# Weights of layer 2 taken over in 14 slots in place of 9, and the third y bank drained one slot earlier

## The chip, the cores and the metric

The kernel runs on one core of one Trainium2 chip. The metric is the device time of one execution in microseconds. The engines are TensorE (PE: matmuls; PEld: its weight loads), VectorE (DVE), ScalarE (ACT), GpSimd (POOL) and SyncE (SP), which here only issues DMAs.

## The reference

```python
sig = 1.0 / (1.0 + np.exp(-f_logit))
f = lower_bound + (1.0 - lower_bound) * sig
for t in range(6080):                     # 2 batches, 256 channels
    h = f[:, t] * h + (1.0 - f[:, t]) * x[:, t]
    y[:, t] = h
x = y.reshape(12160, 256)
h = x @ w_in                              # layer 1: 256 x 2048
x = (h - np.tanh(h)) @ w_out              #          2048 x 256
h = x @ w_in2                             # layer 2, the same sizes
out = np.maximum(0.01 * h, h) @ w_out2
```

## The kernel before, in words

The two layers run one after the other, each in 12 tiles of tokens of both batches: tiles s = 0 to 11 are layer 1, 12 to 23 are layer 2. A tile has 512 columns per batch, the first of each layer (0 and 12) 448. LAST is 11, SWITCH is 12. In a tile, 8 slots g run over the 8 groups of hidden channels. A slot computes a 2 x 2 arrangement of products with seven block products in place of eight (the sums T1 to T4 of inputs and S1 to S4 of weights are Strassen-like), and every product is made of three matmuls, since each factor is split into a rounded high part and a low rest (x_hi and x_lo, wi_hi and wi_lo, g_hi and g_lo, wo_hi and wo_lo). Seven products and eight output pairs make 45 matmuls a slot.

TensorE's order is written out by hand in its slot (L313): the product W11, then output pairs of the slot before, y(C11,0), y(C11,1), y(C22,0); the product S2 with T2; W12 with X21 into p_ps; y(C22,1), y(C21,0); S3 with T3; S1 with T1 into q_ps; y(C21,1), y(C12,0); W22 with T4; S4 with X22 into q_ps; y(C12,1). With 45 equal steps the third output pair begins 9 matmuls after the slot's start, T3's product 24, X22's 39. Four of the products add into one bank of x_ps, the chain. Between them ScalarE copies the chain to part (copy_chain, L502), and each next product of the chain waits for that copy. In the first slot of a tile the outputs still belong to the tile before. In slot 1 the first outputs of the new tile clear the four banks of y_ps, so each of them waits for the drain of its bank (L308).

ScalarE (slot, L554) does, a slot: three copy_chain; in layer 1 the tanh of the four blocks (bend, L532; in layer 2 one leak, L545); the rounding of the four blocks (round_g, L539), that of C12 in the slot after; in slot 7 and slot 0 the roundings of the next tile's inputs (x_round, L500), in slots 1 to 4 of tiles 0 to 10 the tanh and the scaling of the scan's gate (L433, L439), and the drains of the y banks (drain, L547): two in slot 0, two in slot 1. VectorE (slot, L779) adds p_ps and q_ps (add_c11 L732, add_c22 L739, add_c12 L745), makes g (make_g, L758; layer 2 L769, L761), subtracts for the low parts (split_g, L775; x_split, L725), runs the scan (L671, L685), and makes the sums of the next tile's inputs in slots 5 and 6 (L699, L706, L713). TensorE's last product of a slot, S4 with X22, waits for add_c22.

Each group's weights for layer 2 take the place of layer 1's once layer 1 is through with them: SP loads them to a stage of two buffers (load_wi, load_wo), GpSimd forms the four sums of w_in (sum_weights), ScalarE rounds (wi_round L456, wo_round L462), GpSimd subtracts for the low part (wi_split L891, wo_split L898), and the end of that frees the stage for the load after the next. In the kernel before, w_in is rounded in slots 1 to 7 of tile 11 and slot 0 of tile 12, w_out in slots 2 to 7 of tile 11 and slots 0 and 1 of tile 12. Group j of w_in must be there at slot j of tile 12, w_out one slot later.

Of the kernel before, what the change touches and what calls it, by code (L numbers as in the profile page):

```python
# [9 lines left out]
GROUPS = 8  # L10
# [24 lines left out]
def gated_scan_ffn_kernel(  # L35
# [16 lines left out]
    END = 2 * TILES - 1  # L52
    SWITCH = TILES


    def width(s):
        return W_FIRST if isinstance(s, int) and s % TILES == 0 else BANK
# [6 lines left out]
    with ExitStack() as ctx:  # L64
# [81 lines left out]
        def _(sp):  # L146
# [9 lines left out]
            def load_wo(n):  # L156
                g = n % GROUPS
                if n >= 2:
                    sp.wait_ge(wo_ready, n - 1)
                sp.dma_start(  # L160
                    wo_stage[:, n % 2, :], (w_out1, w_out2)[n // GROUPS][:, g * 4 * P:(g + 1) * 4 * P]
                ).then_inc(wo_in[n % 2], 16)
# [21 lines left out]
            def load_raw(s):  # L184
                t = s - SWITCH
                W = width(s)
                sp.wait_ge(x_ready, 7 * s)
                for b in range(2):
                    at = tokens(t, b)
                    sp.dma_start(  # L190
                        raw[:, b::2, :W], y1[:, :, bass.ds(at, W)].rearrange("k p s -> p k s")
                    ).then_inc(raw_in, 16)

            def store(s, layer, b):
                t = s if layer == 1 else s - SWITCH
                W = width(s)
                at = tokens(t, b)
                to = y1 if layer == 1 else out
                sp.wait_ge(y_drained, 4 * s + 2 * b + 2)
                sp.dma_start(  # L200
                    to[:, :, bass.ds(at, W)].rearrange("k p s -> p k s"), y_out[:, b, :, :W]
                ).then_inc(y_stored, 16)
# [48 lines left out]
            load_raw(LAST + 1)  # L251
            store(LAST - 1, 1, 0)
            store(LAST - 1, 1, 1)
            for n in range(10, 16):
                load_wi(n)
                load_wo(n)
            store(LAST, 1, 0)
            store(LAST, 1, 1)
            sp.wait_ge(y_stored, 32 * TILES)
            load_raw(SWITCH + 1)  # L260
            load_raw(SWITCH + 2)
            store(SWITCH, 2, 0)
            store(SWITCH, 2, 1)
# [151 lines left out]
        def _(act):  # L415
# [138 lines left out]
            def slot(s, g, layer, scans, preps):  # L554
                q = 8 * s + g
                W = width(s)
                par = g % 2
                first = isinstance(s, int) and s == 0
                if g == 1 and not first:
                    drain(s - 1, 1, 0)  # L560
                begins = first and g == 0
                if not begins:
                    copy_chain(q, par, 0, W)
                if g == 1 and not first:
                    drain(s - 1, 1, 1)
                if not begins:
                    if g == 0:
                        round_g(s - 1, 7, C12, width(s - 1))
                    else:
                        round_g(s, g - 1, C12, W)  # L570
                if g == 0 and not first:
                    x_round(s, T1)
                    x_round(s, T4)
                if g == 7 and preps:
                    x_round(s + 1, X11)
                if scans and g in (1, 2, 3, 4):
                    squash(s + 1, g - 1)
                    forget_gate(s + 1, g - 1)
                if not begins:
                    copy_chain(q, par, 1, W)  # L580
                if g == 0 and not first:
                    x_round(s, X22)
                if g == 7 and preps:
                    x_round(s + 1, T2)
                    x_round(s + 1, X21)
                if first and g + 1 < GROUPS:
                    wi_round(g + 1)
                if isinstance(s, int) and s == LAST and g >= 1:
                    wi_round(GROUPS + g - 1)
                if isinstance(s, int) and s == SWITCH and g == 0:  # L590
                    wi_round(2 * GROUPS - 1)
                if layer == 1:
                    bend(s, g, C11, W)
                if not begins:
                    copy_chain(q, par, 2, W)
                round_g(s, g, C11, W)
                if first:
                    wo_round(g)
                if isinstance(s, int) and s == LAST and g >= 2:
                    wo_round(GROUPS + g - 2)  # L600
                if isinstance(s, int) and s == SWITCH and g <= 1:
                    wo_round(2 * GROUPS - 2 + g)
                if g == 7 and preps:
                    x_round(s + 1, T3)
                if layer == 1:
                    bend(s, g, C22, W)
                if g == 0 and not first:
                    drain(s - 1, 0, 0)
                    drain(s - 1, 0, 1)
                if layer == 1:  # L610
                    bend(s, g, C21, W)
                else:
                    leak(s, g, W)
                round_g(s, g, C22, W)
                round_g(s, g, C21, W)
                if layer == 1:
                    bend(s, g, C12, W)
# [248 lines left out]
        @block.gpsimd  # L866
        def _(pool):
            def sum_weights(n):
                st = wi_stage[:, n % 2, :, :]
                pool.wait_ge(wi_in[n % 2], 16 * (n // 2 + 1))  # L870
                nc.gpsimd.tensor_tensor(st[:, 4, :], st[:, 0, :], st[:, 1, :], ALU.add).then_inc(s1_ready, 1)
                nc.gpsimd.tensor_tensor(st[:, 6, :], st[:, 2, :], st[:, 0, :], ALU.subtract)
                pool.wait_ge(s1_ready, n + 1)
                nc.gpsimd.tensor_tensor(st[:, 5, :], st[:, 4, :], st[:, 2, :], ALU.subtract).then_inc(s2_ready, 1)
                pool.wait_ge(s2_ready, n + 1)
                nc.gpsimd.tensor_tensor(st[:, 7, :], st[:, 3, :], st[:, 5, :], ALU.subtract).then_inc(sums_w_ready, 1)

            def first_wi_split():
                pool.wait_ge(first_wi_hi_ready, 1)
                nc.gpsimd.tensor_tensor(  # L880
                    wi_lo[:, 0, W22:S1, :], wi_stage[:, 0, 1:4, :], wi_hi[:, 0, W22:S1, :].bitcast(F32), ALU.subtract
                ).then_inc(first_wi_ready, 1)
                pool.wait_ge(wi_hi_ready, 1)
                nc.gpsimd.tensor_tensor(
                    wi_lo[:, 0, S1:, :], wi_stage[:, 0, 4:8, :], wi_hi[:, 0, S1:, :].bitcast(F32), ALU.subtract
                ).then_inc(wi_ready, 1)

            def wi_split(n):
                g = n % GROUPS
                pool.wait_ge(wi_hi_ready, n + 1)  # L890
                nc.gpsimd.tensor_tensor(  # L891
                    wi_lo[:, g, :, :], wi_stage[:, n % 2, 1:8, :], wi_hi[:, g, :, :].bitcast(F32), ALU.subtract
                ).then_inc(wi_ready, 1)

            def wo_split(n):
                g = n % GROUPS
                pool.wait_ge(wo_hi_ready, n + 1)
                nc.gpsimd.tensor_tensor(  # L898
                    wo_lo[:, g, :, :, :].rearrange("p f k n -> p (f k n)"), wo_stage[:, n % 2, :],
                    wo_hi[:, g, :, :, :].rearrange("p f k n -> p (f k n)").bitcast(F32), ALU.subtract,  # L900
                ).then_inc(wo_ready, 1)

            def slot(s, g):
                if s == 0:
                    if g + 2 < GROUPS:
                        sum_weights(g + 2)
                    if g + 1 < GROUPS:
                        wi_split(g + 1)
                    wo_split(g)
                if s == LAST and g >= 1:  # L910
                    wi_split(GROUPS + g - 1)
                if s == LAST and g >= 2:
                    wo_split(GROUPS + g - 2)
                if s == SWITCH and g == 0:
                    wi_split(2 * GROUPS - 1)
                    wo_split(2 * GROUPS - 2)
                if s == SWITCH and g == 1:
                    wo_split(2 * GROUPS - 1)
                if s == LAST:
                    sum_weights(GROUPS + g)  # L920

            def tile(s):
                for g in range(GROUPS):
                    slot(s, g)

            nc.gpsimd.memset(zeros[:, :], 0.0).then_inc(zeros_ready, 1)
            sum_weights(0)
            first_wi_split()
            sum_weights(1)
            tile(0)  # L930
            tile(LAST)
            tile(SWITCH)
# [35 lines left out]
```

## Time and profile before

| | us |
|---|---|
| median of 3 runs | 2009.64 |
| lowest, highest | 2007.34, 2010.16 |
| profiled execution, its own time | 2009.86 |
| span of that profile | 2007.9 |

The profile has a page of sums, timelines, waits, and sums over chosen windows. Times in it are from the span's start. In a timeline a row says start, duration, engine, line and operation, what is written and read, and in brackets how long the engine was idle before and what ended that. Matmuls are pipelined: each shows 0.39 us at 512 columns while one starts every 0.227 us. A slot starts with its first matmul into x_ps. Loop tiles have the same lines for every iteration.

### The profile page before, as it was taken

Reading aid. Unit: us, or ns where it says so; the run is one execution under the profiler, and the core shown is the slowest. Engines: PE = TensorE matmul, PEld = TensorE weight load, DVE = VectorE, ACT = ScalarE, POOL = GpSimd, SP = SyncE. Lnnn points to the kernel's source line nnn. Section 1 sums busy time; section 2 is a strip of 40 time slices with the busy share of each in tenths; the row PEclk is TensorE's granted clock in tenths of the full one; section 3 lists DMA queues with packets and bytes.
Section 4 is the critical chain, followed back from the end, with each engine's and each line's share of the span. In section 5 each row is a group of like instructions: output and inputs, shape, how many; then the busy total and the mean of one; then the engine's idle time right before and its main releaser. Section 6 shows DMA issues by size and latency. Waiting matters only on the chain.

```text
span 2007.9 us, 28460 instructions
## 1 busy us (share of the span) xinstructions
PE 1975.6 (98%) x8699; PEld 1626.0 (81%) x8700; DVE 1614.2 (80%) x2463; ACT 1264.3 (63%) x2217; POOL 108.5 (5%) x102
## 2 busy tenths in 40 slices
PE   8899999999999999999999999999999999999999
PEld 5678888888888888888779888888888888888887
DVE  7888888888888888888887787787777877778776
ACT  6677777877777777777665554554555545555454
POOL 5500000000000000000530000000000000000000
PEclk9999999999999999999999999999999999999999
DMA  3210101101001011011110110100101101011000
GB/s 115 69 40 22 64 32 31 52 14 59 32 30 52 30 44 42 21 63 44 42 58 1 40 43 1 42 15 27 42 0 42 42 0 42 0 42 42 0 21 21
DMA packets 38215, 71.13 MB, mean 35 GB/s; under 512 B 3360, under 2 KB 5920, under 8 KB 38176
## 3 DMA queue, kind: packets, MB, share of 16 engines
q1 hardware_dynamic: 38176, 70.66, 10.4%
q8 instruction: 18, 0.29, 0.1%
q14 instruction: 21, 0.17, 0.0%
HBM read 45.75 MB, written 24.90 MB: 35 GB/s over the span
## 4 chain that ended last, share of the span: by engine, by line
PE 84%; DVE 8%; ACT 3%; issue 2%; POOL 1%; DMA 1%; SPq 0%; DVEq 0%; ACTq 0%
PE y_ps L297 15%; PE y_ps L298 15%; PE y_ps L299 15%; PE x_ps L289 7%; PE x_ps L288 7%; PE x_ps L287 7%; PE q_ps L288 4%; PE q_ps L287 4%; PE q_ps L289 4%; DVE full L758 3%; PE p_ps L287 2%; PE p_ps L289 2%; PE p_ps L288 2%; ACT full L532 2%; DVE g_lo L775 2%
## 5 line engine op out<-in xcount | busy, mean ns | idle before, releaser
L539 ACT CAST g_hi<-full 128x512 fp32r<-128x512 f32 (+1 forms) x768 | 472.7, 616 | 272.7 <-DVE full L758 137.6
L775 DVE TENSOR_TENSOR g_lo<-full,g_hi 128x512 fp32r<-128x512 f32 (+1 forms) x768 | 513.1, 689 | 141.9 <-ACT g_hi L539 136.8
L297 PE MATMUL y_ps<-g_hi,wo_hi 128*128 128x512 f32 (+1 forms) x1536 | 598.5, 390 | 15.5 <-DVE g_lo L775 9.6
L299 PE MATMUL y_ps<-g_hi,wo_lo 128*128 128x512 f32 (+1 forms) x1536 | 595.5, 388 | 0.0
L298 PE MATMUL y_ps<-g_lo,wo_hi 128*128 128x512 f32 (+1 forms) x1536 | 595.5, 388 | 0.0
L504 ACT COPY part<-x_ps 128x512 f32<-128x512 f32 (+1 forms) x576 | 331.5, 576 | 239.6 <-PE x_ps L289 234.2
L297 PEld LDWEIGHTS y_ps<-g_hi,wo_hi 128*128 128x128 f32 x1536 | 288.7, 188 | 84.1 <-DVE g_lo L775 15.5
L299 PEld LDWEIGHTS y_ps<-g_hi,wo_lo 128*128 128x128 f32 x1536 | 288.7, 188 | 57.2
L298 PEld LDWEIGHTS y_ps<-g_lo,wo_hi 128*128 128x128 f32 x1536 | 288.8, 188 | 56.5
L287 PE MATMUL x_ps<-x_hi,wi_hi 128*128 128x512 f32 (+1 forms) x768 | 299.1, 389 | 5.4 <-DVE x_lo L725 3.7
L288 PE MATMUL x_ps<-x_lo,wi_hi 128*128 128x512 f32 (+1 forms) x768 | 297.7, 388 | 0.0
L289 PE MATMUL x_ps<-x_hi,wi_lo 128*128 128x512 f32 (+1 forms) x768 | 297.6, 388 | 0.0
L758 DVE TENSOR_TENSOR full<-part,full 128x512 f32<-128x512 f32 (+1 forms) x288 | 222.3, 772 | 10.4 <-ACT full L532 8.1
L532 ACT ACTIVATE full<-part 128x512 f32<-128x512 f32 (+1 forms) x288 | 180.9, 628 | 68.5 <-DVE part L732 61.7
L739 DVE TENSOR_TENSOR part<-q_ps,part 128x512 f32<-128x512 f32 (+1 forms) x192 | 131.2, 683 | 90.8 <-PE q_ps L289 86.4
L769 DVE SCALAR_TENSOR_TENSOR full<-part 128x512 f32<-128x512 f32 (+1 forms) x288 | 198.1, 688 | 1.7
L287 PEld LDWEIGHTS x_ps<-x_hi,wi_hi 128*128 128x128 f32 x768 | 144.4, 188 | 38.6 <-DVE x_lo L725 3.4
L289 PEld LDWEIGHTS x_ps<-x_hi,wi_lo 128*128 128x128 f32 x768 | 144.3, 188 | 28.7
L288 PEld LDWEIGHTS x_ps<-x_lo,wi_hi 128*128 128x128 f32 x768 | 144.4, 188 | 28.2
L732 DVE TENSOR_TENSOR part<-p_ps,part 128x512 f32<-128x512 f32 (+1 forms) x192 | 130.9, 682 | 37.5 <-PE p_ps L289 37.4
L287 PE MATMUL q_ps<-x_hi,wi_hi 128*128 128x512 f32 (+1 forms) x384 | 150.1, 391 | 5.7 <-DVE part L739 5.6
L288 PE MATMUL q_ps<-x_lo,wi_hi 128*128 128x512 f32 (+1 forms) x384 | 148.9, 388 | 0.0
(55 smaller groups left out, 1731.1 us busy)
## 6 DMA issues: line engine op xcount, KB each, us to landing
gate<-f_logit SPq DMA_DIRECT2D x44, 256.0 KB, 2.7
drive<-x SPq DMA_DIRECT2D x44, 256.0 KB, 2.9
y<-y_out SPq DMA_DIRECT2D x22, 512.0 KB, 2.8
raw<-y SPq DMA_DIRECT2D x22, 512.0 KB, 4.3
out<-y_out SPq DMA_DIRECT2D x21, 512.0 KB, 2.8
wi_stage<-w_in SPq DMA_DIRECT2D x16, 256.0 KB, 3.7
wo_stage<-w_out SPq DMA_DIRECT2D x16, 256.0 KB, 3.0
y_out<-f_logit SPq DMA_DIRECT2D x4, 224.0 KB, 3.8
```

Source lines behind the costliest of these rows:

```text
L287: nc.tensor.matmul(bank, hi, x_hi[:, i, :W], start=start, stop=False, skip_group_check=True)
L288: nc.tensor.matmul(bank, hi, x_lo[:, i, :W], start=False, stop=False, skip_group_check=True)
L289: return nc.tensor.matmul(bank, lo, x_hi[:, i, :W], start=False, stop=stop, skip_group_check=True)
L297: nc.tensor.matmul(bank, hi, g_hi[:, g % 2, c, :W], start=start, stop=False, skip_group_check=True)
L298: nc.tensor.matmul(bank, hi, g_lo[:, g % 2, c, :W], start=False, stop=False, skip_group_check=True)
L299: return nc.tensor.matmul(bank, lo, g_hi[:, g % 2, c, :W], start=False, stop=stop, skip_group_check=True)
L504: nc.scalar.copy(part[:, par, i, :W], x_ps[:, par, :W]).then_inc(chain_copied, 1)
L532: nc.scalar.activation(full[:, c, :W], block_source(g % 2, c, W), ACT.Tanh).then_inc(bent_ready, 1)
L539: nc.scalar.copy(g_hi[:, g % 2, c, :W], full[:, c, :W]).then_inc(g_hi_ready, 1)
L758: ins = nc.vector.tensor_tensor(full[:, c, :W], h, full[:, c, :W], ALU.subtract)
L769: ins = nc.vector.scalar_tensor_tensor(out=full[:, c, :W], in0=h, scalar=LEAK, in1=h, op0=ALU.mult, op1=ALU.max)
L775: nc.vector.tensor_tensor(g_lo[:, par, c, :W], full[:, c, :W], g_hi[:, par, c, :W].bitcast(F32), ALU.subtract).then_inc(g_split, 1)
```

## The change

Four things. The weights' rounding follows two lists of slots, counted from slot 0 of tile 11: w_in at 1, 3, 5, 7, 8, 10, 11, 13 and w_out at 2, 4, 6, 8, 9, 11, 12, 14, so over 14 slots, with two groups' work in slots 8 and 11 only. GpSimd forms a group's four sums right ahead of that group's split and no longer at the end of each slot of tile 11. SP's order is changed to fit: the loads of w_out 13 and of groups 14 and 15 come after the stores of tile 11, and the raw input of tile 13 is loaded ahead of them, waiting only for the stores up to tile 10. Last, the drain of the third bank (b = 1, k = 0) moves in ScalarE's order in every tile from the start of slot 1 to slot 0, between the roundings of C22 and C21; TensorE's, VectorE's and GpSimd's other work is as before.

```diff
--- before.py
+++ after.py
@@ -52,6 +52,17 @@
     END = 2 * TILES - 1
     SWITCH = TILES
 
+
+
+
+    WI_SLOT = (1, 3, 5, 7, 8, 10, 11, 13)
+    WO_SLOT = (2, 4, 6, 8, 9, 11, 12, 14)
+
+    def taken_over(s, g, slots):
+        if not isinstance(s, int) or s not in (LAST, SWITCH):
+            return None
+        at = 8 * (s - LAST) + g
+        return slots.index(at) if at in slots else None
 
     def width(s):
         return W_FIRST if isinstance(s, int) and s % TILES == 0 else BANK
@@ -251,13 +262,19 @@
             load_raw(LAST + 1)
             store(LAST - 1, 1, 0)
             store(LAST - 1, 1, 1)
-            for n in range(10, 16):
+            for n in (10, 11, 12):
                 load_wi(n)
                 load_wo(n)
+            load_wi(13)
             store(LAST, 1, 0)
             store(LAST, 1, 1)
+            sp.wait_ge(y_stored, 32 * LAST)
+            load_raw(SWITCH + 1)
+            load_wo(13)
+            for n in (14, 15):
+                load_wi(n)
+                load_wo(n)
             sp.wait_ge(y_stored, 32 * TILES)
-            load_raw(SWITCH + 1)
             load_raw(SWITCH + 2)
             store(SWITCH, 2, 0)
             store(SWITCH, 2, 1)
@@ -556,8 +573,6 @@
                 W = width(s)
                 par = g % 2
                 first = isinstance(s, int) and s == 0
-                if g == 1 and not first:
-                    drain(s - 1, 1, 0)
                 begins = first and g == 0
                 if not begins:
                     copy_chain(q, par, 0, W)
@@ -585,10 +600,9 @@
                     x_round(s + 1, X21)
                 if first and g + 1 < GROUPS:
                     wi_round(g + 1)
-                if isinstance(s, int) and s == LAST and g >= 1:
-                    wi_round(GROUPS + g - 1)
-                if isinstance(s, int) and s == SWITCH and g == 0:
-                    wi_round(2 * GROUPS - 1)
+                j = taken_over(s, g, WI_SLOT)
+                if j is not None:
+                    wi_round(GROUPS + j)
                 if layer == 1:
                     bend(s, g, C11, W)
                 if not begins:
@@ -596,10 +610,9 @@
                 round_g(s, g, C11, W)
                 if first:
                     wo_round(g)
-                if isinstance(s, int) and s == LAST and g >= 2:
-                    wo_round(GROUPS + g - 2)
-                if isinstance(s, int) and s == SWITCH and g <= 1:
-                    wo_round(2 * GROUPS - 2 + g)
+                j = taken_over(s, g, WO_SLOT)
+                if j is not None:
+                    wo_round(GROUPS + j)
                 if g == 7 and preps:
                     x_round(s + 1, T3)
                 if layer == 1:
@@ -612,6 +625,8 @@
                 else:
                     leak(s, g, W)
                 round_g(s, g, C22, W)
+                if g == 0 and not first:
+                    drain(s - 1, 1, 0)
                 round_g(s, g, C21, W)
                 if layer == 1:
                     bend(s, g, C12, W)
@@ -907,17 +922,13 @@
                     if g + 1 < GROUPS:
                         wi_split(g + 1)
                     wo_split(g)
-                if s == LAST and g >= 1:
-                    wi_split(GROUPS + g - 1)
-                if s == LAST and g >= 2:
-                    wo_split(GROUPS + g - 2)
-                if s == SWITCH and g == 0:
-                    wi_split(2 * GROUPS - 1)
-                    wo_split(2 * GROUPS - 2)
-                if s == SWITCH and g == 1:
-                    wo_split(2 * GROUPS - 1)
-                if s == LAST:
-                    sum_weights(GROUPS + g)
+                j = taken_over(s, g, WI_SLOT)
+                if j is not None:
+                    sum_weights(GROUPS + j)
+                    wi_split(GROUPS + j)
+                j = taken_over(s, g, WO_SLOT)
+                if j is not None:
+                    wo_split(GROUPS + j)
 
             def tile(s):
                 for g in range(GROUPS):
```

## Rows read from the trace of the kernel before

The columns of the windows: stretch, its us, then for PE, PEld, DVE, ACT and POOL the busy us (and instructions), granted clock, DMA share, GB/s.

**Rows 1.** The page, part 1: busy us, share of the span, instructions

```profile
PE 1975.6 (98%) x8699; PEld 1626.0 (81%) x8700; DVE 1614.2 (80%) x2463; ACT 1264.3 (63%) x2217; POOL 108.5 (5%) x102
```

**Rows 2.** Busy time in windows, one each of tiles 5, 11, 12, 15: columns below

```profile
440.53:522.67 82.14, 81.92 (x361) 67.49 (x360) 69.41 (x108) 61.60 (x108) 0.00 (x0) 1.00 0.11 38
933.46:1022.61 89.15, 84.38 (x361) 66.83 (x360) 76.55 (x97) 63.42 (x112) 39.26 (x37) 1.00 0.16 55
1022.61:1100.63 78.02, 75.41 (x362) 67.36 (x361) 62.25 (x101) 42.40 (x82) 8.56 (x8) 1.00 0.09 31
1263.35:1344.95 81.60, 81.60 (x361) 67.57 (x360) 62.50 (x99) 42.80 (x76) 0.00 (x0) 1.00 0.07 26
```

**Rows 3.** Waits of TensorE's weight loads: total us, times, longest

```profile
PEld y_ps L297 <- ACT y_out L552: 6.2, 10, 0.7
```

**Rows 4.** Timeline of TensorE, tile 5, slot 1: start us, us, instruction

```profile
450.73 0.39 PE L287 MATMUL x_ps<-x_hi,wi_hi 128*128 128x512 f32 x1
...
453.16 0.50 PE L297 MATMUL y_ps<-g_hi,wo_hi 128*128 128x512 f32 x1 [0.22 <-ACT y_out L552]
```

**Rows 5.** Timeline of ScalarE, tile 5, slots 0 and 1

```profile
451.48 0.62 ACT L539 CAST g_hi<-full 128x512 fp32r<-128x512 f32 x1 [0.33 <-DVE full L758]
...
452.54 0.56 ACT L552 COPY y_out<-y_ps 128x512 f32<-128x512 f32 x1
...
453.96 0.64 ACT L539 CAST g_hi<-full 128x512 fp32r<-128x512 f32 x1
...
455.88 0.56 ACT L504 COPY part<-x_ps 128x512 f32<-128x512 f32 x1
```

**Rows 6.** Timeline of GpSimd, tiles 11 and 12

```profile
949.04 2.13 POOL L891 TENSOR_TENSOR wi_lo<-wi_stage,wi_hi 128x896 fp32r<-128x896 f32 x1 [61.77 <-ACT wi_hi L456]
...
992.55 2.90 POOL L891 TENSOR_TENSOR wi_lo<-wi_stage,wi_hi 128x896 fp32r<-128x896 f32 x1 [3.21 <-ACT wi_hi L456]
...
1008.65 1.29 POOL L898 TENSOR_TENSOR wo_lo<-wo_stage,wo_hi 128x512 fp32r<-128x512 f32 x1 [1.80 <-ACT wo_hi L462]
...
1033.39 1.68 POOL L898 TENSOR_TENSOR wo_lo<-wo_stage,wo_hi 128x512 fp32r<-128x512 f32 x1
```

**Rows 7.** Timeline of VectorE, tiles 5, 11 and 12

```profile
453.08 0.68 DVE L758 TENSOR_TENSOR full<-part,full 128x512 f32<-128x512 f32 x1
...
949.62 2.09 DVE L758 TENSOR_TENSOR full<-part,full 128x512 f32<-128x512 f32 x1 [0.70 <-ACT full L532]
...
963.67 1.36 DVE L758 TENSOR_TENSOR full<-part,full 128x512 f32<-128x512 f32 x1 [0.36 <-ACT full L532]
...
966.15 1.54 DVE L775 TENSOR_TENSOR g_lo<-full,g_hi 128x512 fp32r<-128x512 f32 x2
...
992.38 1.08 DVE L699 TENSOR_TENSOR sums<-raw 128x896 f32<-128x896 f32 x1
...
1012.42 1.30 DVE L775 TENSOR_TENSOR g_lo<-full,g_hi 128x512 fp32r<-128x512 f32 x2
...
1077.19 1.22 DVE L699 TENSOR_TENSOR sums<-raw 128x1024 f32<-128x1024 f32 x1
```

**Rows 8.** Busy time in windows: tile 11, slots 2, 3, 7; tile 12, slots 0, 1

```profile
954.15:964.35 10.20, 10.20 (x46) 8.45 (x45) 8.28 (x11) 7.55 (x13) 3.42 (x3) 1.00 0.00 0
964.35:975.24 10.89, 10.57 (x46) 8.36 (x45) 9.05 (x12) 7.64 (x13) 5.80 (x7) 1.00 0.15 48
1009.55:1022.62 13.07, 10.79 (x47) 8.29 (x46) 11.65 (x16) 8.81 (x18) 5.98 (x7) 1.00 0.13 41
1022.62:1034.18 11.56, 10.10 (x47) 8.32 (x46) 10.78 (x16) 8.97 (x18) 6.32 (x7) 1.00 0.07 23
1034.18:1044.83 10.65, 9.51 (x47) 8.37 (x45) 8.78 (x13) 5.74 (x12) 2.23 (x2) 1.00 0.44 145
```

**Rows 9.** Timeline of ScalarE, tile 15, slot 1 (layer 2)

```profile
1273.90 0.62 ACT L539 CAST g_hi<-full 128x512 fp32r<-128x512 f32 x1 [0.32 <-DVE full L761]
```

**Rows 10.** Timeline of ScalarE, tile 11, slot 7

```profile
1016.77 0.94 ACT L456 CAST wi_hi<-wi_stage 128x896 fp32r<-128x896 f32 x1
```

## Prediction

> **What bounds the kernel now.** I read the page first: TensorE is busy 98% of the span [rows 1]. Then the busy time by tile. A tile of 8 slots with 512 columns takes 81.60 us in layer 2, with TensorE busy in all of it, at the full clock; that is 10.20 us a slot, 45 matmuls at 0.227 us. With 448 columns a slot takes 9.30 us, 0.207 us a matmul; tile 12 has 448 but its slot 0 still issues 24 output matmuls of 512, so 9.78. What stands above this floor is loss: 0.54 us in tile 5 (nine tiles, 2 to 10, are alike within 0.04), 7.55 in tile 11, and 78.02 - (9.78 + 7 x 9.30 = 74.88) = 3.14 in tile 12 [rows 2]. The rest of the span (tile 0, the tail) is not touched by the change. So at most 9 x 0.54 + 0.76 (tile 1, 82.80 us in the same kind of window, less the 0.44 of its slot 0) + 7.55 + 3.14 = 16.3 us can be had.
>
> Second, what ends TensorE's idle time. The drain of y_ps (L552) ends ten of its waits, one a tile [rows 3]. In tile 5, slot 1 starts at 450.73. The third output pair, y(C22,0), would start 9 matmuls later at 452.77; it starts at 453.16, after the third drain, 452.54 + 0.56 = 453.10 [rows 4, 5]. The slot loses 0.54, so the loss is the end of the release, less the nominal start, plus 0.21: the weights' load in front is no longer hidden. I use that rule below: loss = release - nominal + 0.2, and none when the release is over 0.2 early.
>
> Third, the takeover. From 949.04 GpSimd works 2.13 us on wi_lo; make_g of C11 on VectorE, which normally takes 0.69, starts at 949.62 and takes 2.09, to 0.55 after GpSimd's end [rows 6, 7]. wo_lo does the same to make_g of C22, 1.36 in place of 0.69 [rows 7]. In slot 1 (wi alone) and 2 nothing is lost inside; slot 2 lasts 10.20 [rows 8]. But slot 2 has wi and wo, its VectorE chain ends late (the split of C22, 966.15 + 0.68 = 966.83), and y(C22,0) of slot 3, nominally 964.35 + 2.04 = 966.39, waits: 0.44 + 0.2, measured 0.69. From then on each slot holds both and each loses 0.7 to 2.9 [rows 8]. Two deadlines decide, in time from the slot's start: the split of C22 of the slot before by 1.82, and add_c22 by 8.62 (X22 nominally 8.84).
>
> **Part 1, the drain of the third bank (22 tiles).** The same copy, 0.56 us at a pitch of 0.47; it moves in ACT's order from ahead of slot 1's copy_chain to slot 0, between the roundings of C22 and C21. It waits for the last output matmul of slot 0, one pitch ahead of slot 1 [rows 4] and so done at about 450.73 - 0.23 + 0.39 = 450.9, and ACT comes free at 451.15 (it idles 0.33 before the rounding of C21 at 451.48) [rows 5]. So it costs ACT nearly nothing: round C21 moves from 451.48 to 451.53, and behind it bend C12 by as much; the split of C21 on VectorE starts at 452.48 anyway. The third bank is free at about 451.6 in place of 453.10, 1.1 ahead of need. That stall of 0.54 goes. The fourth drain comes 0.4 earlier, also free.
> What is late next? In tiles 1 to 10 slot 1 also carries the tanh and the gate of the scan in front of the second copy_chain, and T3 waits for that copy. Before: round C12 at 453.96, copy at 455.88, end 456.45 [rows 5]; T3 nominally at slot start + 5.44 = 456.17, in fact at 456.73 because TensorE was 0.55 late. After: round C12 cannot start before make_g of C12 ends, 453.08 + 0.68 = 453.77 [rows 7], so ACT's chain gains only 0.15, the copy ends at 456.30, and TensorE, now on time, meets it: 456.30 - 456.17 + 0.2 = 0.33. The split of C22, 1.83 after the slot's start against 1.82, may add 0.02. Gain per tile 0.54 - 0.35 = 0.2, by ten tiles 2.0 us. Bounds: 0 (the copy binds fully) to 5.6 (it does not). Tile 11 has no scan: all of its 0.29 goes (in part 2's sum). In layer 2 slot 1 has no loss now and ACT idles 0.32 before its rounding of C21 at 1273.90 [rows 9]; the drain, waiting for slot 0's last output (slot 1 starts at 1273.55, so done at about 1273.7), shifts it by about 0.35, with over 0.6 to spare for copy_chain: 0.
>
> **Part 2, the takeover.** The same 8 wi_round (0.94 on ACT), 8 wo_round (0.61), 16 splits and 32 sums on GpSimd, 16 DMAs; nothing is added. Tile 11: wi in slots 1, 3, 5, 7, wo in 2, 4, 6. Tile 12: wi in 0, 2, 3, 5, wo in 0, 1, 3, 4, 6. SP's queue: the loads of tile 12's second half now stand behind the stores of tile 11 and a load of raw, all issued by slot 1 of tile 12; the weights are first rounded in slot 2 or 3: covered. A load late by a slot would cost ten us; I see no such wait.
> wi alone: the rounding starts 4.08 after the slot's start; make_g C11 ends 3.70 later (0.94 + 0.08 + 2.13 + 0.55), add_c22 4.30 later = 8.38, before 8.62. Cost 0 (slots 1, 3). The sums that follow at GpSimd now fall behind the next wo split.
> wo alone: GpSimd holds 8.0 to 9.3, make_g C22 ends at 9.87, and as in slot 2 of before the split of C22 ends 1.80 later, 1.47 into the next slot, before 1.82. Cost 0 (slots 2, 4). Bounds of each of these four: 0 to 0.7, what slot 3 of before pays.
> Slot 5: sums13 (1.08) runs first and GpSimd takes 2.90 in place of 2.13 [rows 6, 7], so add_c22 ends 0.77 later, 9.15: 9.15 - 8.84 + 0.2 = 0.5.
> Slot 6: sums4 is held too; before, the split of C22 came 3.2 after GpSimd's end (1012.42 + 0.70 against 1009.94) [rows 7, 6]; now 9.3 + 3.2 = 12.5, 2.3 into slot 7: 2.3 - 2.04 + 0.25 = 0.5.
> Slot 7: the three x roundings of the next tile stand ahead of wi_round. It started 7.22 into the slot with TensorE 1.76 late [rows 10]; now both are 1.27 earlier, 5.95 and 0.5. add_c22 ends 10.25 against 9.34: 0.9 + 0.2 = 1.1. Slot 7 loses 1.6 in all, before 2.87.
> Tile 12, slot 0: the split of C22 of slot 7 comes without wo's hold but with the sums', 2.4 into the slot: 2.4 - 2.04 + 0.25 = 0.6, before 1.78. Slot 1: both splits run back to back in slot 0 as before (GpSimd 1033.39 + 1.68 [rows 6]), behind the x roundings as before: 1.35, unchanged. Slots 2 to 4: in layer 2 make_g C11 waits for no ACT and runs before GpSimd's split; 0, bounds 0 to 0.3 each. Slot 5: here sums13 of 1.22 [rows 7] stands ahead of make_g again, add_c22 ends 8.69 against 8.06: 0.8. Slot 6 has sums4 and the wo split: 0.45 in slot 7. Bounds of these two: 0 to 0.9.
> Sum after: 0.5 + 1.6 + 0.6 + 1.35 + 0.8 + 0.45 = 5.3, before 7.55 + 3.14 = 10.7. Gain 5.4; with the bounds 3 to 9.
>
> Total 2.0 + 5.4 = 7.4 us of the profiled execution's 2009.86 us (0.2 above the median of the runs): 2002.5.
>
> The Trainium skill, SBUF — State Buffer, section "A bandwidth-pool intuition that's wrong", gives a blocked instruction's end as the holder's end + ~115 ns, and it measured a DMA. If a blocked make_g started only then it would end 0.115 + 0.69 = 0.80 after GpSimd, not 0.55, and seven holds on the path would take back 7 x 0.25 = 1.8 us: 2004.3. The trace has 0.55 (949.62 + 2.09 against 949.04 + 2.13), so it should not come.
>
> **Rivals.** (a) The copy for T3 does not bind: part 1 gives 5.6. For it: the margin is a calculation over six instructions. Against: copy_chain followed the gate without a gap before. 1998.9, chance 0.14. (b) Part 1 gives nothing, the copy being later still: 2004.5, 0.08. (c) The holds keep their price wherever they stand, so that the 10.4 us move into tile 12 and only part 1 remains. For it: layer 2 has deadlines alike, and the sum over 13 slots of 0.7 would be 9. Against: slots 1 and 2 of before absorb theirs. 2007.8, 0.15. (d) Slower: the drain's wait for slot 0's last output holds ACT in every tile, with the roundings of C21, bend C12, and copy_chain behind it. It decides once the drain ends more than 0.6 after my figure; a further 0.3 then costs 0.3 + 0.2 in each of 22 tiles, 11 us, less 5.4 of part 2: 2015.5, 0.04. (e) A held instruction ends 0.80 after its holder, as above: 2004.3, 0.02. The forecast keeps 0.57.
>
> **Numbers.** (a) to (c) nearly all lie inside 1998.5 to 2006.5, save (c) itself and (d), 0.19 outside. 0.2% is 4.0 us, about what a measurement tells here: faster (below 2005.8) is the forecast, (a), (b), (e), 0.80; same 0.16, slower 0.04.
>
> **What would show it.** Slot 1 of tiles 2 to 10 at 10.55 (10.75 before), with the stall in front of T3, released by copy_chain, and none by L552. Tile 11 at about 83.7 (89.15), slots 1 to 4 at 10.20, slot 7 at 11.8; tile 12 at 78.1 (78.02), with slot 1 still at 10.65 and slot 5 at 10.1. Slot 1 at 10.20 is (a); tile 12 well above 80 is (c); a stall in layer 2's slot 0 or 1 is (d). Wrong also if a wait for a weight's load appears at GpSimd.

## The result, and the profile after

The changed kernel takes 2002.99 us (median of 9 runs, 2001.63 to 2004.97), the kernel before 2009.57 us in the runs beside it: a ratio of 0.9971, 95% interval 0.996 to 0.9981. The profiled execution took 2002.87 us with a span of 2000.9 us; that of before had 2009.86 and 2007.9.

The page of the changed kernel, part 1, which answers to [rows 1]:

```profile
span 2000.9 us, 28462 instructions
PE 1975.0 (99%) x8700; PEld 1625.8 (81%) x8700; DVE 1613.1 (81%) x2463; ACT 1263.8 (63%) x2217; POOL 108.6 (5%) x102
```

TensorE's instructions and clock are as before. Of the 7.0 us of span that are gone, 6.4 are idle time (32.3 before, 25.9 now) and 0.6 are busy time. Where from, by tile: busy time in windows of the changed kernel, one each of tile 5, slot 1 of tile 5, tiles 11, 12 and 15 (columns as in [rows 2]).

```profile
439.51:521.53 82.02, 81.99 (x361) 67.43 (x360) 69.41 (x108) 61.56 (x108) 0.00 (x0) 1.00 0.11 38
449.72:460.30 10.58, 10.55 (x47) 8.29 (x46) 9.05 (x14) 8.51 (x16) 0.00 (x0) 1.00 0.40 146
931.61:1015.47 83.86, 82.48 (x361) 67.33 (x360) 70.57 (x97) 60.38 (x106) 23.78 (x23) 1.00 0.14 46
1015.47:1093.60 78.13, 75.54 (x362) 67.20 (x360) 66.65 (x100) 45.05 (x85) 24.83 (x21) 1.00 0.13 44
1256.37:1337.97 81.60, 81.60 (x362) 67.57 (x361) 62.49 (x99) 42.85 (x76) 0.00 (x0) 1.00 0.07 26
```

Tile 5 takes 82.02 in place of 82.14 us, tile 11 83.86 in place of 89.15, tile 12 78.13 in place of 78.02, and layer 2's other tiles stay at 81.60 [rows 2]. All of tiles 1 to 10 together are 1.5 us shorter, tile 11 5.3 shorter, tile 12 0.1 longer. So three quarters of the gain are tile 11's. The 0.3 us that are left lie in tile 0, where the two kernels do the same, and they are no gain of the change: from its first product to tile 1, tile 0 takes between 94.0 and 96.1 us in the seven profiles whose code is the same there. A difference of 2 us between two whole times can therefore be tile 0's alone, and the readings below rest on windows of tiles, not on the times.

What TensorE's weight loads wait for, the changed kernel (answers to [rows 3]):

```profile
PEld y_ps L314 <- DVE g_lo L790: 9.0, 11, 1.4
PEld x_ps L304 <- ACT part L521: 5.7, 13, 0.5
```

L552's waits of [rows 3], ten of 6.2 us in all, have no row any more. In their place copy_chain (ACT part, L521 in this kernel) has 13 waits; 3 of them were there before, in tile 0.

### The profile page after: what moved, and what is told of

Same layout as the page of the kernel before. It is cut to its first block, busy times and chain, and to the rows that moved or that the text cites. A ratio compares the mean times of both kernels' runs of the same rounds, so it can differ in the third digit from the quotient of the medians.

```text
span 2000.9 us, 28462 instructions
## 1 busy us (share of the span) xinstructions
PE 1975.0 (99%) x8700; PEld 1625.8 (81%) x8700; DVE 1613.1 (81%) x2463; ACT 1263.8 (63%) x2217; POOL 108.6 (5%) x102
## 4 chain that ended last, share of the span: by engine, by line
PE 91%; DVE 4%; POOL 1%; DMA 1%; ACT 1%; issue 1%; SPq 0%; DVEq 0%; ACTq 0%
PE y_ps L314 16%; PE y_ps L316 16%; PE y_ps L315 16%; PE x_ps L304 8%; PE x_ps L306 8%; PE x_ps L305 8%; PE q_ps L304 4%; PE q_ps L306 4%; PE q_ps L305 4%; PE p_ps L306 2%; PE p_ps L304 2%; PE p_ps L305 2%; DVE full L773 1%; DVE g_lo L790 1%; DMA wi_stage<-w_in 1%
## 5 line engine op out<-in xcount | busy, mean ns | idle before, releaser
L521 ACT COPY part<-x_ps 128x512 f32<-128x512 f32 (+1 forms) x576 | 332.7, 578 | 235.7 <-PE x_ps L306 230.3
L773 DVE TENSOR_TENSOR full<-part,full 128x512 f32<-128x512 f32 (+1 forms) x288 | 216.5, 752 | 9.4 <-ACT full L549 7.1
L784 DVE SCALAR_TENSOR_TENSOR full<-part 128x512 f32<-128x512 f32 (+1 forms) x288 | 202.6, 704 | 1.7
```

What stands on the lines that cost most here:

```text
L521: nc.scalar.copy(part[:, par, i, :W], x_ps[:, par, :W]).then_inc(chain_copied, 1)
L773: ins = nc.vector.tensor_tensor(full[:, c, :W], h, full[:, c, :W], ALU.subtract)
L784: ins = nc.vector.scalar_tensor_tensor(out=full[:, c, :W], in0=h, scalar=LEAK, in1=h, op0=ALU.mult, op1=ALU.max)
```

## Experiments

All kernels are compared with the kernel before, and their windows with the changed kernel's above. The runs of before that stood beside the changed kernel had a median of 2009.57 us, those beside the first four experiments 2009.80, those beside the last three 2010.32; so a distance from the changed kernel's median is good to about 1 us. Two parts were taken apart first.

**The drain alone.** On the kernel before:

```diff
-                if g == 1 and not first:
-                    drain(s - 1, 1, 0)
...
                 round_g(s, g, C22, W)
+                if g == 0 and not first:
+                    drain(s - 1, 1, 0)
                 round_g(s, g, C21, W)
```

> The kernel before with the drain of the third bank moved alone. Theory 1 (the copy for T3 is next late in the slots that carry a scan): slot 1 of tiles 2 to 10 goes from 10.75 to 10.6, with the stall now in front of T3, released by copy_chain; tile 11's slot 1 from 10.49 to 10.20; with tile 1 some 1.8 us less, 2007.8, which the times can hardly tell from before but the windows can. Theory 2 (the drain was all of it): slot 1 goes to 10.20 in every tile, 5.6 us less, 2004.0. The takeover's losses stay as before: tile 11 at 88.9, tile 12 at 78.0.

Measured: 2007.95 us, ratio 0.999 (0.9981 to 0.9999), where theory 1 said 2007.8 and theory 2 2004.0. The interval nearly reaches 1, so it is the windows that decide. Windows of this kernel: tiles 5, 11 and 12, and the waits of its weight loads on copy_chain.

```profile
440.31:522.31 82.00, 81.99 (x361) 67.41 (x360) 69.40 (x108) 61.53 (x108) 0.00 (x0) 1.00 0.12 38
932.34:1021.30 88.96, 84.12 (x361) 66.78 (x360) 76.72 (x97) 63.34 (x112) 38.71 (x37) 1.00 0.17 55
1021.30:1099.19 77.89, 75.38 (x361) 67.34 (x360) 62.23 (x101) 42.22 (x82) 8.53 (x8) 1.00 0.09 31
```

```profile
PEld x_ps L287 <- ACT part L504: 5.9, 13, 0.5
```

Tile 5 goes from 82.14 to 82.00, nearly as in the changed kernel (82.02), and slot 1 from 10.75 to 10.60. Tiles 1 to 10 together are 1.6 us shorter. Tile 11 (88.96) and tile 12 (77.89) keep the takeover's losses. So part 1 is worth 0.14 us a tile and not 0.54, and a wait for copy_chain is what remains.

**The slots alone.** The changed kernel with the drain back at the start of slot 1 (the edit above, reversed).

> The changed kernel with the drain of the third bank back at the start of slot 1: the takeover in 14 slots alone. If the two parts are independent: tiles 1 to 10 as in the kernel before (82.15 each), tile 11 at 84.1 (83.87 and the 0.29 of the drain), tile 12 at 78.1, and 2004.8 in all. If the moved drain was needed for the spread of the weights to pay (ScalarE is too full at the start of slot 1 otherwise), tiles 11 and 12 keep more, 85 to 88 and over 78.1, and the time is 2006 to 2009.

Measured: 2005.12 us, ratio 0.9977 (0.9968 to 0.9986). Windows of tiles 5, 11 and 12:

```profile
442.00:524.17 82.17, 81.94 (x362) 67.49 (x360) 69.41 (x108) 61.67 (x108) 0.00 (x0) 1.00 0.11 38
934.99:1019.14 84.15, 82.82 (x362) 67.26 (x361) 70.59 (x97) 60.36 (x106) 23.79 (x23) 1.00 0.13 45
1019.14:1097.35 78.21, 75.52 (x361) 67.24 (x360) 66.65 (x100) 45.23 (x85) 24.90 (x21) 1.00 0.13 44
```

The two parts are independent: the 0.29 of slot 1 comes back in tile 11 (84.15 against 83.86), tile 5 is back at 82.17 (82.14 before), tile 12 is at 78.21 against 78.13. The parts' medians, 1.9 and 4.7 us below the runs of before beside them, add to the 6.6 of the whole.

**What the takeover costs.** GpSimd's splits of layer 2 cut to 16 columns, everything else kept. The low parts of layer 2's weights are left out but for these columns, and TensorE multiplies with layer 1's in their place: it has the same work and GpSimd has less, but the outputs are less exact:

```diff
+                if n >= GROUPS:
+                    nc.gpsimd.tensor_tensor(wi_lo[:, g, 0, :16], wi_stage[:, n % 2, 1, :16], ...)
+                    return
...
+                if n >= GROUPS:
+                    nc.gpsimd.tensor_tensor(wo_lo[:, g, 0, 0, :16], wo_stage[:, n % 2, :16], ...)
+                    return
```

> The changed kernel with GpSimd's splits of layer 2's weights cut to 16 columns (left out: the low parts of layer 2's weights, but for these columns; layer 1's stay in their place). ScalarE's roundings, the loads and the four sums stay. Theory 1 (VectorE is held by GpSimd's split, and that alone reaches TensorE): the losses of slots 5, 7 and of tile 12's slots 0, 1 and 5 go; tile 11 at 81.6 to 82.0, tile 12 at 74.9 to 75.4, 1997.6 in all. Theory 2 (the 0.94 and 0.61 us of roundings put into ScalarE's order do it): at least half of the 5.5 us stays, 2000.2 or more.

Measured: 1996.42 us (0.9933, 0.9918 to 0.9949), 1.2 below theory 1's figure. Windows of tiles 11 and 12, and VectorE's rows of slot 5 of tile 11:

```profile
931.96:1013.56 81.60, 81.60 (x361) 67.59 (x360) 63.20 (x99) 60.23 (x107) 12.18 (x23) 1.00 0.14 47
1013.56:1087.17 73.61, 73.61 (x361) 67.62 (x360) 56.98 (x99) 45.75 (x86) 10.47 (x21) 1.00 0.14 47
```

```profile
987.85 1.08 DVE L714 TENSOR_TENSOR sums<-raw 128x896 f32<-128x896 f32 x1
988.85 0.71 DVE L773 TENSOR_TENSOR full<-part,full 128x512 f32<-128x512 f32 x1
```

Tile 11 is at the floor, 81.60, with all of ScalarE's roundings, all loads and all sums still in it. Make_g behind sums13 takes 0.71 where the changed kernel has 2.61 (below). So the loss of tile 11 goes with the length of GpSimd's splits, and the one path from them into tile 11 that the rows show is VectorE's held instructions; theory 2 falls. Tile 12, at 73.61, has no stall either and is below the 74.88 that the prediction took for its floor; that is told in the last section.

**What slot 1 of the scan's tiles waits for.** One instruction of ScalarE moved, on the changed kernel:

```diff
+                if scans and g == 1:
+                    squash(s + 1, 0)
                 if not begins:
                     if g == 0:
                         round_g(s - 1, 7, C12, width(s - 1))
...
                 if scans and g in (1, 2, 3, 4):
-                    squash(s + 1, g - 1)
+                    if g > 1:
+                        squash(s + 1, g - 1)
                     forget_gate(s + 1, g - 1)
```

> The changed kernel with one instruction of ScalarE moved: in slot 1 of tiles 0 to 10 the tanh of the scan's gate comes ahead of the rounding of C12, in the time in which ScalarE idles for it. The second copy_chain then ends some 0.4 earlier, at 5.15 to 5.2 after the slot's start, where T3 needs it by 5.22. Theory 1 (that copy is what slot 1 waits for now): slot 1 of tiles 2 to 10 goes from 10.61 to 10.20 or 10.25, 3.7 us less than the changed kernel, 1999.3. Theory 2 (something else is as late: the split of C12, or the adds behind the scan on VectorE): slot 1 stays within 0.1 of 10.61, 2002 to 2003.

Measured: 1998.98 us (0.9948, 0.9934 to 0.9961), 4.0 below the changed kernel's median. The edit reaches tile 0 too. The windows of tiles 5 and 12, and ScalarE's rows of its slot 1, which starts at 447.32 (tanh, rounding of C12, second copy_chain):

```profile
437.12:518.79 81.67, 81.67 (x361) 67.49 (x360) 69.49 (x108) 61.47 (x108) 0.00 (x0) 1.00 0.12 39
1011.04:1088.67 77.63, 74.79 (x361) 67.08 (x360) 66.93 (x100) 45.09 (x85) 24.95 (x21) 1.00 0.13 45
```

```profile
450.10 0.68 ACT L450 ACTIVATE gate<-gate 128x512 f32<-128x512 f32 x1
450.63 0.65 ACT L556 CAST g_hi<-full 128x512 fp32r<-128x512 f32 x1
...
451.86 0.61 ACT L521 COPY part<-x_ps 128x512 f32<-128x512 f32 x1
```

The copy ends at 452.47, 5.15 into the slot, and the stall in front of T3 is gone; slot 1 takes 10.28 and the tile 81.67. Of the 0.08 that is left, half stands at y(C22,0), whose split ended 1.84 into the slot, against 1.82; the other half was not traced. Not all of the gain is this copy's. The two profiles are 4.9 us apart: 3.4 in tiles 1 to 10, 1.0 in tile 0, where the code differs too but which varies by as much without that, and 0.5 in tile 12, whose code is the changed kernel's (77.63 against 78.13; see the last section). Theory 1 stands: TensorE did wait for that copy, and ScalarE's idle time ahead of the rounding of C12 could be spent.

**The slots with sums13.** Same number of slots and operations. Two groups of w_in go one slot ahead, two groups of w_out take the slots that they leave, and SP's loads are ordered to fit (not shown):

```diff
-    WI_SLOT = (1, 3, 5, 7, 8, 10, 11, 13)
-    WO_SLOT = (2, 4, 6, 8, 9, 11, 12, 14)
+    WI_SLOT = (1, 3, 4, 7, 8, 10, 11, 12)
+    WO_SLOT = (2, 5, 6, 8, 9, 11, 13, 14)
```

> The changed kernel with w_in's third and last groups moved off the slots in which VectorE runs sums13: w_in in slots 1, 3, 4, 7, 8, 10, 11, 12, w_out in 2, 5, 6, 8, 9, 11, 13, 14. The number of slots and of operations is the same. Theory 1 (slots 5 and 13 lose because sums13 ahead of it delays GpSimd's split and so add_c22): both losses go, slot 5 of tile 11 from 10.73 to 10.20 and slot 5 of tile 12 from 10.17 to 9.30 or 9.12, the rest stays; 1.4 us less than the changed kernel, 2001.6. Theory 2 (a takeover every second slot is what helps, and two w_in in neighbouring slots cost what slots 3 to 6 of before lost): slots 4 and 5 of tile 11 lose 0.5 to 0.9 each and the time is 2003 or more.

Measured: 2001.53 us (0.9955, 0.994 to 0.9971). Windows: tiles 11 and 12, then slot 4 of tile 11 and slot 5 of tile 12.

```profile
932.01:1015.34 83.33, 82.19 (x361) 67.41 (x360) 70.12 (x97) 60.67 (x106) 23.44 (x23) 1.00 0.14 46
1015.34:1092.27 76.93, 74.99 (x361) 67.24 (x360) 65.19 (x100) 45.18 (x85) 24.33 (x21) 1.00 0.14 45
972.81:983.01 10.20, 10.20 (x46) 8.45 (x45) 8.68 (x12) 7.67 (x13) 2.30 (x2) 1.00 0.08 27
1064.50:1073.62 9.12, 9.12 (x47) 8.45 (x46) 8.05 (x13) 4.42 (x9) 1.30 (x1) 1.00 0.00 0
```

Slot 5 of tile 11 (983.01 to 993.21) and of tile 12 lose nothing now, though w_out is taken over there, and slots 3 and 4 of tile 11, with w_in in both, stay at 10.20. Tile 11 drops by 0.53, tile 12 by 1.20. So it is w_in's split behind sums13, in front of make_g, that cost the 0.53 and the 0.87, and not the spacing of the takeovers. w_out's shorter split in the same slot costs nothing; its length and its place differ at once, and the two were not taken apart. (The further 0.33 of tile 12 is TensorE's pace, see the last section. Taken each against the runs of before beside it, this kernel is 2.2 us faster than the changed one; its windows account for 1.7.)

**Around all busy slots.** SP's loads are again ordered to fit.

```diff
-    WI_SLOT = (1, 3, 5, 7, 8, 10, 11, 13)
-    WO_SLOT = (2, 4, 6, 8, 9, 11, 12, 14)
+    WI_SLOT = (1, 2, 3, 4, 9, 10, 11, 12)
+    WO_SLOT = (5, 9, 10, 11, 12, 13, 14, 15)
```

> The changed kernel with the takeover kept off the slots in which VectorE or ScalarE has the next tile's inputs: w_in in slots 1, 2, 3, 4, 9, 10, 11, 12, w_out in 5, 9, 10, 11, 12, 13, 14, 15, SP's loads in the order in which the stages come free. Slots 9 to 12 hold both. Theory 1 (what a hold costs depends only on what else is in the slot; layer 2's slots 1 to 4 have room for two): tile 11 at 81.6 to 81.8, tile 12 at 75.0 to 76.3; 4.3 us less than the changed kernel, 1998.7. Theory 2 (two holds in one slot cost TensorE 0.5 to 1.3 wherever they are): slots 10 to 13 lose that each, tile 12 at 77 to 79, and the time is 2000.5 to 2002.

Measured: 1999.47 us (0.9949, 0.9933 to 0.9964). Windows of tiles 11, 12 and 13:

```profile
931.41:1013.25 81.84, 81.84 (x361) 67.42 (x360) 69.56 (x99) 60.27 (x105) 20.55 (x21) 1.00 0.12 40
1013.25:1088.97 75.72, 75.38 (x362) 67.03 (x360) 63.12 (x97) 45.67 (x86) 27.80 (x23) 1.00 0.16 53
1088.97:1171.03 82.06, 81.59 (x360) 67.55 (x361) 63.57 (x101) 42.67 (x76) 0.00 (x0) 1.00 0.07 25
```

Tile 11 loses 0.24, tile 12 is at 75.72, in the range of theory 1: slots 2 to 5 of tile 12 take 9.37 to 9.53 though slots 1 to 4 hold both splits. Against the faster of TensorE's two paces (9.12, last section) two holds in one slot cost 0.2 to 0.4 there, where in slot 0 of tile 12, behind the x roundings, they cost 1.3. Tile 12 as a whole still stands 2.1 above the 73.61 of the short splits. The gain is 3.5 and not 4.3 us because of something that was not expected: tile 13 takes 82.06 in place of 81.17, since w_out's last split, in the slot in which tile 13's inputs are rounded, makes its slot 0 10.64. VectorE's last x split takes 1.37 there in place of 0.69, and y(C22,0) of slot 0 waits for the split of C22 behind it.

**Both together.** The slots of the run above with the tanh of the run before it.

> The slots of the run before this one (w_in in 1, 2, 3, 4, 9, 10, 11, 12, w_out in 5, 9, 10, 11, 12, 13, 14, 15) and the tanh of the gate ahead of the rounding of C12 in slot 1 of the scan's tiles. If the two gains add: 4.3 and 4.0 us less than the changed kernel, 1994.7. If they share a stall, 1996 or more.

Measured: 1994.95 us (5 runs, 1994.91 to 1996.24), ratio to the kernel before 0.9926 (0.9912 to 0.9939), and the full computation. Windows of tiles 5, 11 and 12:

```profile
437.39:519.04 81.65, 81.65 (x361) 67.49 (x360) 69.48 (x108) 61.61 (x108) 0.00 (x0) 1.00 0.12 39
927.43:1009.03 81.60, 81.60 (x362) 67.57 (x360) 69.22 (x99) 60.54 (x105) 21.61 (x21) 1.00 0.12 40
1009.03:1084.73 75.70, 75.22 (x361) 67.03 (x359) 63.15 (x97) 45.76 (x86) 27.77 (x23) 1.00 0.16 53
```

The two gains add, as far as 1 us can be told: tiles 1 to 10 are 3.4 us shorter than the changed kernel's, as with the tanh alone, tile 12 is at 75.70, and tile 11 has lost even its 0.24. This kernel is 15.4 us below the runs of the kernel before beside it and 8.0 below the changed kernel's median.

## Why the prediction was right, and where it was not

2002.5 was forecast, 2002.99 measured, with the gain in nearly the parts that were named: 2.0 + 5.4 forecast, 1.5 + 5.2 in the two profiles. That the total came within 0.5 us is in part luck: the two parts together fell 0.7 short, and tile 0, which the change doesn't touch, gave back 0.3.

**Part 1, what is late next.** As forecast, the drain's wait went in every tile and a wait of T3 for copy_chain took most of its place. ScalarE and TensorE in tile 5, slots 0 and 1, of the changed kernel: the moved drain, the roundings of C21 and C12, the second copy_chain; slot 1's first matmul and T3's.

```profile
450.01 0.61 ACT L569 COPY y_out<-y_ps 128x512 f32<-128x512 f32 x1
450.49 0.65 ACT L556 CAST g_hi<-full 128x512 fp32r<-128x512 f32 x1
...
452.86 0.62 ACT L556 CAST g_hi<-full 128x512 fp32r<-128x512 f32 x1 [0.22 <-DVE full L773]
...
454.77 0.57 ACT L521 COPY part<-x_ps 128x512 f32<-128x512 f32 x1
```

```profile
449.71 0.39 PE L304 MATMUL x_ps<-x_hi,wi_hi 128*128 128x512 f32 x1
...
455.38 0.50 PE L304 MATMUL x_ps<-x_hi,wi_hi 128*128 128x512 f32 x1
```

The drain starts at 450.01, 0.30 into the slot (451.03 on the clock of [rows 5]), and the rounding of C21 follows at once: the order cost nothing. The copy ends at 454.77 + 0.57 = 455.34, 5.63 into the slot, forecast 5.57; T3 is nominally at 5.44 and starts at 5.67. That is the term that was mis-sized: tile 5 keeps 0.42 of loss (0.38 of it in slot 1) in place of 0.35, and the ten tiles gained 0.15 each in place of 0.2. The rounding of C12 began 0.11 after make_g's end (452.06 + 0.69), where the working left it 0.04 (453.96 less the gain of 0.15, against 453.77), and that is the miss of the copy; why it starts later here was not looked into. Rival (a), the copy does not bind, falls with the drain alone, and the run with the tanh moved shows what (a) would have given: in tiles 1 to 10 3.4 us more, 4.9 in all of the 5.6. Rival (b), part 1 gives nothing, falls with the windows of the drain alone, 1.6 us in tiles 1 to 10.

**Part 2, slot by slot.** The windows of the changed kernel: tile 11 slots 5 and 7, tile 12 slots 0, 1 and 5 (slots 1 to 4 and 6 of tile 11 are at 10.20). The first two windows begin and end 0.07 us late; their lengths are the slots'.

```profile
982.68:993.41 10.73, 10.50 (x47) 8.37 (x46) 9.96 (x13) 7.16 (x13) 4.67 (x5) 1.00 0.16 49
1003.60:1015.53 11.93, 10.79 (x47) 8.29 (x46) 10.79 (x15) 8.76 (x16) 6.36 (x8) 1.00 0.15 45
1015.47:1026.17 10.70, 10.05 (x46) 8.29 (x45) 9.91 (x16) 8.48 (x16) 3.33 (x2) 1.00 0.00 0
1026.17:1036.76 10.59, 9.53 (x46) 8.37 (x45) 8.82 (x13) 5.56 (x12) 2.85 (x3) 1.00 0.67 224
1064.66:1074.83 10.17, 9.54 (x46) 8.37 (x45) 9.44 (x13) 4.94 (x10) 4.74 (x5) 1.00 0.00 0
```

| slot | floor | loss forecast | measured | before |
|---|---|---|---|---|
| tile 11, 1 to 4 | 10.20 | 0 | 0 | 0.29, 0, 0.69, 0.89 |
| tile 11, 5 | 10.20 | 0.5 | 0.53 | 1.62 |
| tile 11, 6 | 10.20 | 0 | 0 | 1.20 |
| tile 11, 7 | 10.20 | 1.6 | 1.73 | 2.87 |
| tile 12, 0 | 9.78 | 0.6 | 0.92 | 1.78 |
| tile 12, 1 | 9.30 | 1.35 | 1.29 | 1.35 |
| tile 12, 5 | 9.30 | 0.8 | 0.87 | 0 |
| tile 12, 6 and 7 | 18.60 | 0.45 | 0.16 | 0 |

Slot 5 is the mechanism in its plainest form. GpSimd, VectorE and TensorE there:

```profile
987.74 2.90 POOL L906 TENSOR_TENSOR wi_lo<-wi_stage,wi_hi 128x896 fp32r<-128x896 f32 x1 [3.21 <-ACT wi_hi L473]
```

```profile
987.57 1.08 DVE L714 TENSOR_TENSOR sums<-raw 128x896 f32<-128x896 f32 x1
988.57 2.61 DVE L773 TENSOR_TENSOR full<-part,full 128x512 f32<-128x512 f32 x1
991.11 0.68 DVE L754 TENSOR_TENSOR part<-q_ps,part 128x512 f32<-128x512 f32 x1
```

```profile
991.84 0.50 PE L304 MATMUL q_ps<-x_hi,wi_hi 128*128 128x512 f32 x1 [0.23 <-DVE part L754]
```

sums13 runs first, GpSimd's split stands until 990.64, make_g ends 0.54 later at 991.18, add_c22 ends at 991.79, and X22 starts right behind it. The forecast had add_c22 9.15 into the slot, which began at 982.61; it ended at 991.79 - 982.61 = 9.18. The 0.55 from the holder's end to the held instruction's end is seen again (0.54), so rival (e), with 0.80, falls. Its 0.80 was an estimate: the ~115 ns that the Trainium skill (SBUF — State Buffer, section "A bandwidth-pool intuition that's wrong") gives for a DMA blocked behind VectorE, and a full instruction behind them.

make_g took 2.61 us with the full split in front of it and 0.71 with the short one. The Trainium skill (SBUF — State Buffer, section "Who interferes with whom") says that a VectorE instruction with two inputs in SBUF and a GpSimd instruction that reads SBUF exclude each other, and that the later one waits for all of the earlier. The trace agrees: this make_g's two inputs are in SBUF, and it ended only after GpSimd's split. That of C21, which reads x_ps in PSUM, was not held: in the kernel before it took its usual 0.68 at 1011.22, while one of GpSimd's sums ran from 1010.71 to 1011.61.

The largest miss is tile 12's slot 0, 0.92 for 0.6. VectorE around the end of tile 11's slot 7: the split of C11 and the x split, both while GpSimd forms the sums of the group that comes next, and later the splits of C22 and C21:

```profile
1014.01 1.01 DVE L790 TENSOR_TENSOR g_lo<-full,g_hi 128x512 fp32r<-128x512 f32 x1
1014.94 0.88 DVE L740 TENSOR_TENSOR x_lo<-sums,x_hi 128x448 fp32r<-128x448 f32 x1
...
1017.54 1.28 DVE L790 TENSOR_TENSOR g_lo<-full,g_hi 128x512 fp32r<-128x512 f32 x2
```

The step that was mis-sized is the release, the split of C22 of slot 7: forecast 2.4 into the slot, it ended at 1017.54 + 0.68 = 1018.22, 2.75 in. The first two rows take 1.01 and 0.88 where 0.69 and 0.62 are usual, so the sums cost VectorE 0.6 in all: four short instructions of GpSimd's held up two of VectorE's. Slots 6 and 7 of tile 12 came out 0.3 better for the reason in the last section.

Rival (c), the holds keep their price wherever they stand, would have put tile 12 above 80 us; it is at 78.13. The holds of slots 1 to 4 of tile 11 cost nothing, nor do those of slots 1 to 3 of tile 12, one of which has both splits; so (c) falls. Rival (d), ScalarE held by the moved drain in layer 2, falls with tiles 14 to 22 at 81.60 in every kernel with that drain. SP's new order never showed: no split waited for a load.

## What to carry to other kernels

When one engine is busy 98% of the time, write down for each of its waits by when the release must come, from the slot's start, and where the second latest release stands: here the wait removed was worth 0.54 us a tile, and the next release, 0.4 us too late in its turn, took back three quarters until one independent instruction was moved into an idle gap ahead of it. GpSimd's splits held up those of VectorE's instructions that have both inputs in SBUF until 0.5 us behind their end, so background work on GpSimd is best put by what VectorE has queued in that slot, not by even spacing: two splits in an easy slot cost 0.2 to 0.4 us, one split behind a long VectorE instruction 0.5 to 0.9, and where the slot has slack, nothing.

## What was not expected of the hardware

TensorE has two steady paces for the same stream of 448 columns at the full clock. Rows of the kernel before and of the one with short splits, tile 12: the window of a slot.

```profile
1044.83:1054.13 9.30, 9.30 (x47) 8.45 (x46) 6.60 (x12) 4.56 (x9) 0.00 (x0) 1.00 0.16 63
```

```profile
1041.58:1050.70 9.12, 9.12 (x47) 8.45 (x46) 6.35 (x12) 5.56 (x10) 0.79 (x2) 1.00 0.06 16
```

Both slots have 45 matmuls, no stall and 8.45 us of weight loads, and one takes 9.30 (0.207 us each), the other 9.12 (0.203 us). The changed kernel has 9.30 in slots 2 to 4 of tile 12 and 9.12 from the stall of slot 5 on; with short splits it is 9.12 from slot 1 on. The code alone doesn't decide it: with the tanh moved, tile 12's code is the changed kernel's, and its slots 2 and 3 take 9.12 and not 9.30. So the pace often changes at a stall and then stays; but with w_in moved off sums13 it went from 9.30 to 9.12 within slot 4, where no stall is seen. Over seven slots the pace is worth 1.3 us, about what the run with short splits was below its forecast, and slots 6 and 7 of the changed kernel lose so little because they are counted against the slow one: slot 6 takes 9.12 and slot 7 9.64, so slot 7's loss is 0.5 against the pace that it ran at, near the forecast 0.45. Each kernel has one profile here, so up to 1.3 us between two tiles 12 can be the pace and not the kernel. What decides the pace stays open; at 512 columns tiles 14 to 22 take 81.60 in every profile, 10.20 a slot.
